# The last chunk's mix of two experts: three scalings and three additions become one VectorE pass a tile

## What was changed

The second rows of the last chunk get one semaphore a tile instead of one for all three. ScalarE no longer scales these rows, and GpSimd no longer adds the last chunk's rows. Instead VectorE, behind its last `y_row` copy, makes `second * weight + first` in one instruction a tile, and ScalarE issues the store of a tile when its pass is counted. ScalarE's store of the chunk before stands in its program where it stood, now with no scaling of the last chunk ahead of it. The lines by which GpSimd takes up the experts' weights are the same in both kernels.

```diff
-        second_in = [sem(f"second_in_{i}") for i in range(CHUNKS)]
+        second_in = [sem(f"second_in_{i}") for i in range(CHUNKS - 1)]
+        last_second_in = [sem(f"last_second_in_{t}") for t in range(CHUNK_TILES)]
+        last_mixed = sem("last_mixed")
...
-                gather_chunk(c, 1, second_in[c])
+                if c < CHUNKS - 1:
+                    gather_chunk(c, 1, second_in[c])
+                else:
+                    for t in range(CHUNK_TILES):
+                        gather(chunk_rows(c, 1)[:, t, :], slots_u[:, CHUNK_TILES * c + t, 1:2], last_second_in[t])
                 if c + 2 < CHUNKS:
                     gather_chunk(c + 2, 0, first_in[c + 2])
                 if 1 <= c < CHUNKS - 1:
                     add(c - 1)
-            add(CHUNKS - 1)
...
             for c in range(CHUNKS):
-                scale(c, 1, second_in, second_scaled)
+                if c < CHUNKS - 1:
+                    scale(c, 1, second_in, second_scaled)
...
             for t in range(CHUNK_TILES):
-                act.wait_ge(rows_added, CHUNK_TILES * c + t + 1)
+                act.wait_ge(last_mixed, t + 1)
                 act.dma_start(out_rows(c)[:, t, :], chunk_rows(c, 1)[:, t, :]).then_inc(rows_out, 16)
...
             dve_hT(dve, t)
             dve_y(dve, t)
 
+
+            dve.wait_ge(first_scaled, CHUNK_TILES * CHUNKS)
+            for t in range(CHUNK_TILES):
+                dve.wait_ge(last_second_in[t], 16)
+                n, row = CHUNK_TILES * c + t, chunk_rows(c, 1)[:, t, :]
+                nc.vector.scalar_tensor_tensor(out=row, in0=row, scalar=kept[:, 1, n:n + 1],
+                                               in1=chunk_rows(c, 0)[:, t, :], op0=ALU.mult, op1=ALU.add
+                                               ).then_inc(last_mixed, 1)
```

## What the kernel has to compute

```python
# attention: 4 x 8 heads, 576 positions, head_dim 64, causal window of 64
x = attention(q, k, v)                      # 2304 tokens x 512
# dense gated layer, 512 -> 1536 -> 512
xn = x / sqrt(mean(x * x) + 1e-6) * rms_g
x = (silu(xn @ w_gate) * (xn @ w_val)) @ w_out
# eight experts, two for each token, 512 -> 1024 -> 512
noisy = x @ w_gate2 + log1p(exp(x @ w_noise)) * noise
top2, weights = the two largest of noisy, softmax over the two
out = sum over the two: weight * (relu(x @ w1[e]) @ w2[e])
```

## Where the time went without the edit

| | |
|---|---|
| median of 3 runs | 1098.14 us |
| profiled execution, its own time | 1096.95 us |
| its span in the trace | 1095.1 us |
| PE busy | 1069.6 us (98%) |
| VectorE (DVE) busy | 577.2 us (53%) |
| ScalarE (ACT) busy | 324.2 us (30%) |
| GpSimd (POOL) busy | 398.3 us (36%) |
| granted TensorE clock | 0.995 |

### One profiled run, no edit

The page is one execution under the profiler, slowest core; times in us unless marked ns, Lnnn a source line. Parts: engine busy times, 40 slices in busy tenths (PEclk is TensorE's granted clock), DMA queues, the critical chain, the costliest instruction groups (busy, mean ns, idle before and its releaser), DMA issues.

```text
span 1095.1 us, 20078 instructions
## 1 busy us (share of the span) xinstructions
PE 1069.6 (98%) x6053; PEld 933.8 (85%) x6054; DVE 577.2 (53%) x1209; ACT 324.2 (30%) x713; POOL 398.3 (36%) x370
## 2 busy tenths in 40 slices
PE   8999999999999999999999999999999999999995
PEld 7878999999999999999987788888888888888884
DVE  6777345353453453453457855555555555555561
ACT  7996113232332432431452011020303020200331
POOL 3557991220220220310276215060707051431485
PEclk9999999999999999999999999999999999999998
DMA  7876525411311312201265435261616253422675
GB/s 216 268 244 202 173 87 179 129 58 28 117 58 30 115 58 39 105 39 29 71 209 182 127 81 161 48 199 38 202 47 189 50 159 81 121 70 60 174 232 186
DMA packets 199347, 133.18 MB, mean 122 GB/s; under 512 B 128720, under 2 KB 160864, under 8 KB 199296
## 3 DMA queue, kind: packets, MB, share of 16 engines
q1 hardware_dynamic: 177440, 75.14, 25.3%
q10 hardware_dynamic: 16032, 38.47, 10.5%
q0 software_dynamic: 5824, 18.95, 5.1%
HBM read 85.87 MB, written 42.73 MB: 117 GB/s over the span
## 4 chain that ended last, share of the span: by engine, by line
PE 86%; POOL 7%; DMA 2%; ACT 1%; DVE 1%; issue 1%; POOLq 0%; ACTq 0%; SPq 0%; DVEq 0%
PE bank L812 25%; PE bank L971 19%; PE bank L987 19%; PE bank L844 12%; PE bank L1000 3%; PE bank L758 3%; POOL mlp_weights L576 2%; PE bank L785 2%; POOL expert_parts L681 1%; PE bank L768 1%; PE bank L752 1%; POOL mlp_weights L573 1%; DMA token_rows_b<-expert_rows,slots_u 1%; ACT p_sb L1122 1%; PE bank L888 1%
## 5 line engine op out<-in xcount | busy, mean ns | idle before, releaser
L812 PE MATMUL bank<-x_parts,mlp_weights 128*128 128x384 f32 x1704 | 310.8, 337 | 0.3 <-POOL mlp_weights L576 0.3
L812 PEld LDWEIGHTS bank<-x_parts,mlp_weights 128*128 128x128 f32 x1704 | 298.1, 188 | 7.3 <-issue 0.7
L971 PE MATMUL bank<-expert_parts,xT_high 128*128 (+1 forms) x688 | 216.7, 396 | 1.0 <-POOL expert_parts L681 1.0
L987 PE MATMUL bank<-expert_parts,hT_high 128*128 (+1 forms) x688 | 213.4, 392 | 3.9 <-DVE hT_low L1681 3.9
L681 POOL TENSOR_TENSOR expert_parts<-raw_expert_a,expert_parts 128x512 fp32r<-128x512 f32 x64 | 81.3, 1301 | 240.0 <-ACT expert_parts L1269 239.7
L844 PE MATMUL bank<-mlp_weights,hidden_parts 128*128 128x512 f32 x648 | 162.1, 394 | 0.0
L987 PEld LDWEIGHTS bank<-expert_parts,hT_high 128*128 128x128 f32 x688 | 129.7, 189 | 31.8 <-POOL expert_parts L681 2.9
L971 PEld LDWEIGHTS bank<-expert_parts,xT_high 128*128 128x128 f32 x688 | 125.6, 188 | 25.6 <-issue 1.6
L844 PEld LDWEIGHTS bank<-mlp_weights,hidden_parts 128*128 128x128 f32 x648 | 120.1, 188 | 23.6 <-issue 1.0
L987 PE MATMUL bank<-expert_parts,hT_low 128*128 (+1 forms) x344 | 134.6, 391 | 0.0
L971 PE MATMUL bank<-expert_parts,xT_low 128*128 (+1 forms) x344 | 134.3, 390 | 0.0
(11 more groups left out here) (206 smaller groups left out, 1207.4 us busy)
## 6 DMA issues: line engine op xcount, KB each, us to landing
raw_expert_a<-in_w ACTq DMA_DIRECT2D x32, 512.0 KB, 4.2
raw_expert_b<-in_w ACTq DMA_DIRECT2D x32, 512.0 KB, 4.5
x_row<-routed_rows SPq DMA_DIRECT2D x172, 64.0 KB, 2.5
expert_rows<-y_row SPq DMA_DIRECT2D x43, 256.0 KB, 2.0
expert_rows<-zeros SPq DMA_DIRECT2D x4, 2304.0 KB, 11.5
v_sb<-in_v SPq DMA_DIRECT2D x32, 256.0 KB, 3.5
q_sb<-in_qT SPq DMA_DIRECT2D x16, 288.0 KB, 3.4
k_sb<-in_kT SPq DMA_DIRECT2D x16, 288.0 KB, 3.8
```

The costliest lines, as they stand in the source:

```text
L812: last = nc.tensor.matmul(bank[:, 0:CHUNK], w_sb[:, i, wp, at:at + P], xp[:, par, part, k, :], start=n == 0, stop=n == 3 * KB - 1)
L971: last = nc.tensor.matmul(ps[half][:, 0:512], (xTh, xTl)[xp][:, buf, k, :], ew_sb[:, bass.ds(slot, 1), wp, k * F2 + half * 512:k * F2 + ha ...
L987: last = nc.tensor.matmul(ps[5][:, 0:D], (hTh, hTl)[hp][:, f, :], ew_sb[:, bass.ds(slot, 1), 2 + wp, f * D:(f + 1) * D].rearrange("p a n - ...
```

## Forecast, written ahead of the run

Nearly all of the span was taken as TensorE's, with the last chunk's mix setting the end behind its last matmul. A mix shorter by 3.0 us gave 1098.14 - 3.0 = 1095.1 us, range 1092.5 to 1097.9.

## Timing with the edit

Faster: a run takes 0.71% less time than it did.

| | before | after |
|---|---|---|
| median | 1097.23 us (4 runs) | 1089.65 us (4 runs) |
| lowest to highest | 1096.21 to 1098.96 | 1087.49 to 1091.84 |
| profiled execution, its own time | 1096.95 us | 1091.84 us |
| its span in the trace | 1095.1 us | 1090.0 us |

The ratio is 0.9929, with a 95% interval of 0.9904 to 0.9955: the change takes 7.6 us. In two later series beside the kernel before, the same kernel gave 0.9938 (0.9924 to 0.9953) and 0.9943 (0.9928 to 0.9958). The forecast was 1095.1 us.

A forecast was written before the change was run, and what follows sets the result against it.

The forecast's parts named there:

- the closing: At the end of the span, behind the landing of the last store: some 4 us, taken as fixed.
- The length of the mix: Last chunk's tail: three VectorE passes of 0.69 us replace three scalings and three GpSimd additions, 3.0 us less.
- the gathers would land in time: Last chunk's second rows: third gather lands at 1084.21, before the third VectorE pass, with 0.9 us to spare.
- The early 768 KB store slows the gathers: Store of the chunk before, leaving at about 1078, may delay the third gather by up to 1 or 2 us.
- the prediction's way to no gain: Early store holds the gathers back its whole 3.7 us, passes queue, last store leaves at 1088.6; time 1098.5 us.

## Review

### Why the prediction was wrong

The forecast was 1095.1 us, 3.0 us less than before, in a range down to 1092.5. Measured were 1089.65 us and 7.6 us less.

- **The step that failed is the closing**, the time at the end for which the trace shows no work. The prediction took "some 4 us of closing", behind the landing of the last store, as fixed and gave the change nothing for them. Of those 4.3 us (1088.8 + 2.0 to 1095.1) 0.5 were left (1087.5 + 2.0 to 1090.0). With nothing but a wait for the passes added at the end of GpSimd's program in the new kernel, they were 6.45 us and the time 1095.2 us. With a wait for two gathers, which ends sooner, the new kernel rose by 2.1 us by its median, and its span ended 6.5 us after the second of them had landed.
- **The length of the mix was right.** It was said that three VectorE passes of 0.69 us behind the last `y_row` copy would replace three scalings and three GpSimd additions, for 3.0 us. The passes take 2.07 us in all (each is recorded with 0.74 to 0.75 us, their starts 0.66 apart), and the mix ends 2.7 instead of 5.8 us after the last matmul: 3.1 us. GpSimd's additions took 1.27 us each on tiles of the same size. The Trainium skill, "GPSIMD Engine Reference", section "Elementwise — side-by-side cycle accounting", says that a two-input elementwise operation is about twice as slow there as on VectorE; the trace of the kernel in which VectorE made these additions agrees, with 0.68 us each.
- **That the gathers would land in time was right, but only with waits by tile, and with hardly anything to spare.** The prediction gave the third gather 0.9 us to spare. It landed at 1082.51 + 4.2 = 1086.7 us, and its pass began at 1085.42 + 2 x 0.66 = 1086.74. In the run with the wait for two gathers it came late, and the pass waited 0.25 us. With one wait for all three the passes stood idle for 0.94 us and the median time rose by 1.2 us.
- **The early 768 KB store slows the gathers, as was feared, and the delay was just covered.** The three gathers took 5.0, 4.3 and 4.2 us instead of 3.4, 3.5 and 3.7, yet no pass waited in the profile of the new kernel. With the store held back they took 3.3 to 3.6 us. The Trainium skill, "DMA: Bandwidth & Descriptors", section "Queues, rings and completion order", says that a DMA engine takes turns between its queues packet by packet; a slowing by 0.5 to 1.6 us, not by the whole 3.7 us of the store, which was the prediction's way to no gain, fits this, though no run here looks at single packets. Missed was that the early store also helps: with it held back until the gathers had landed, the last stores needed 3.6 instead of 2.0 us, the span ended 4.55 instead of 2.5 us behind the last pass, and the kernel took 1.9 us more (medians; the single times overlap). In the old tail the store did not matter (moved forward alone it gave 1.0005 of the old time, 0.9995 to 1.0014), because GpSimd's closing ended later than it in any case.
- **The sum.** 3.1 us of mix and 3.8 us of closing are 6.9 us, between the 6.6 of the two later series and the 7.6 of the first. The prediction also started from 1098.14 us, the median of three runs, where the kernel before had medians of 1096.7 to 1097.3 us in the later series.

### What to carry to other kernels

The last instruction on GpSimd is not the end of GpSimd: where the span ends several microseconds behind the last DMA's activity (here 4.6 us before, 0.8 after), look for the engine whose program ended last and for what follows it, before calling that time fixed. Moving work or a wait off GpSimd at the end of a kernel can then gain its own length and the uncovered part of the closing as well, and the gain stops where another end, here the landing of the last stores, takes over. Once the stores set the end, wait tile by tile and send large earlier stores away before the last small ones.

### What the runs showed of the hardware

GpSimd's closing reached 6.25 to 6.45 us behind the end of its program in the three profiles in which it ended last and that end can be read (6.3 before, 6.45 with the wait for the passes, 6.25 with the early store). It has no instruction in the trace and no DMA activity (from 1090.5 to 1095.1 us in the kernel before the DMA share is 0). Counted from the landing of the gather that GpSimd waited for last, it was 6.5 us in a fourth. In the profiles of the kernel after, the span ended 6.5, 6.9 and 6.5 us after the issue of GpSimd's last gather was over. If the closing takes 6.25 to 6.45 us there too, an estimate from the other profiles, it ends less than 0.7 us before the span, and a still faster mix would soon meet it; no run shows this. Leaving the draining out as well gained nothing measurable there, and whether it would once the stores end sooner was not tried.

Three stores of 256 KB each, sent behind VectorE's instructions of 0.6 to 0.7 us, landed 2.0 us (median; 2.3 in the run in which the third gather came late) after their issue when the 768 KB store had been issued some 6 us before the first of them, 2.6 us when it had been issued 1.5 us before, and 3.6 us when it had been issued 0.4 us before. In the kernel before, with 2.2 us between them and the small stores 1.2 us apart, they took 2.0 us. In the case with 0.4 us ScalarE's issues grew as well, from 0.35 to as much as 1.07 us.

Beside that 768 KB store three gathers from GpSimd landed in 5.0, 4.3 and 4.2 us, and without it in 3.4, 3.5 and 3.7.
